# Last round of the second MLP: own places for four tiles of H, and the second half summed token tile by token tile

**Trace summary.** One profiled execution on the slowest core, in us unless ns is written; L12 is line 12 of the kernel. 1 busy time (PEld: TensorE's weight loads), 2 busy tenths in 40 slices (PEclk: granted clock), 3 DMA queues, 4 the chain that ended last, 5 costly groups with the idle time before them and its releaser, 6 DMA issues.

```text
span 795.8 us, 14067 instructions
## 1 busy us (share of the span) xinstructions
PE 770.9 (97%) x5553; PEld 742.5 (93%) x5553; DVE 551.6 (69%) x705; ACT 355.5 (45%) x963; POOL 278.5 (35%) x248
## 2 busy tenths in 40 slices
PE   8999999999999999899999999999999999999995
PEld 7899899999989999889999999999999999899994
DVE  5677878899948999867977057656676564844561
ACT  4777675363665363654363567542124110511112
POOL 6666722447822558435444322445000000000000
PEclk9999999999999999999999999999999999999999
DMA  8991420040510140510100223240022001210002
GB/s 176 269 279 53 98 61 1 16 99 1 130 30 1 46 100 1 130 31 1 45 13 19 80 74 90 81 135 1 2 80 80 1 1 26 82 52 2 1 1 79
DMA packets 53137, 49.07 MB, mean 62 GB/s; under 512 B 23784, under 2 KB 45064, under 8 KB 52304
## 3 DMA queue, kind: packets, MB, share of 16 engines
q1 hardware_dynamic: 50500, 47.45, 22.0%
q10 hardware_dynamic: 2572, 0.73, 0.4%
HBM read 36.81 MB, written 10.32 MB: 59 GB/s over the span
## 4 chain that ended last, share of the span: by engine, by line
PE 74%; DVE 15%; DMA 3%; ACT 3%; SPq 2%; issue 1%; ACTq 0%; DVEq 0%
PE PS L780 22%; PE PS L782 22%; PE PS L781 22%; DVE qk L1601 3%; SPq L629 2%; DVE sc L1548 2%; DVE tmp L1589 2%; DVE tmp L1539 2%; PE PS L822 1%; PE PS L1027 1%; DMA out<-late 1%; PE PS L805 1%; DMA qk<-q 1%; DVE prs L1624 1%; DMA WOr<-k 1%
## 5 line engine op out<-in xcount | busy, mean ns | idle before, releaser
L2184 POOL TENSOR_TENSOR G<-g,G 128x288 fp32r<-128x288 f32 x128 | 148.9, 1164 | 216.9 <-ACT G L1285 216.6
L780 PE MATMUL PS<-G,WO 128*128 128x288 f32 x512 | 155.8, 304 | 1.8 <-DVE WO L1684 1.2
L781 PE MATMUL PS<-G,WO 128*128 128x288 f32 x512 | 151.7, 296 | 0.0
L782 PE MATMUL PS<-G,WO 128*128 128x288 f32 x512 | 151.4, 296 | 0.0
L780 PE MATMUL PS<-XS,WI 128*128 128x288 f32 x480 | 145.0, 302 | 0.0
L781 PE MATMUL PS<-XS,WI 128*128 128x288 f32 x480 | 141.4, 295 | 0.0
L782 PE MATMUL PS<-XS,WI 128*128 128x288 f32 x480 | 141.3, 294 | 0.0
L1280 ACT ACTIVATE PS<-PS 128x288 f32<-128x288 f32 x128 | 50.9, 397 | 133.1 <-PE PS L782 120.4
L780 PEld LDWEIGHTS PS<-G,WO 128*128 128x128 f32 x512 | 96.6, 189 | 4.8 <-issue 3.3
L781 PEld LDWEIGHTS PS<-G,WO 128*128 128x128 f32 x512 | 97.4, 190 | 0.0
L782 PEld LDWEIGHTS PS<-G,WO 128*128 128x128 f32 x512 | 97.1, 190 | 0.0
(11 more groups left out here) (238 smaller groups left out, 1579.9 us busy)
## 6 DMA issues: line engine op xcount, KB each, us to landing
x_scratch<-x2s SPq DMA_DIRECT2D x8, 576.0 KB, 4.1
late<-x_scratch SPq DMA_DIRECT2D x12, 384.0 KB, 3.8
out<-late SPq DMA_DIRECT2D x15, 256.0 KB
qk<-q SPq DMA_DIRECT2D x6, 576.0 KB, 5.0
qk<-k SPq DMA_DIRECT2D x3, 1152.0 KB, 7.7
vb<-v SPq DMA_DIRECT2D x3, 1152.0 KB, 8.0
WOr<-moe_w_out SPq DMA_DIRECT2D x6, 512.0 KB, 7.5
WIr<-moe_w SPq DMA_DIRECT2D x19, 128.0 KB, 2.3
```

Of the source, the lines that this page charges most:

```text
L780: mm(dst, wt(HI), xt_(HI), start=first, stop=False, skip_group_check=onto)
L781: mm(dst, wt(HI), xt_(LO), start=False, stop=False, skip_group_check=onto)
L782: return mm(dst, wt(LO), xt_(HI), start=False, stop=last, skip_group_check=onto)
L2184: Q.tensor_tensor(G[:, s % NGR, LO], g32[:, s % 2], G[:, s % NGR, HI].bitcast(f32), ALU.subtract).then_inc(g_ready, 1)
```

**Timings so far.**

| | before |
|---|---|
| median of 3 runs | 798.53 us (797.08 to 798.86) |
| the profiled execution's own time | 797.49 us |
| span of the profile | 795.8 us |
| TensorE matmul (PE) busy | 770.9 us, 97% of the span |
| VectorE (DVE) busy | 551.6 us, 69% |
| ScalarE (ACT) busy | 355.5 us, 45% |
| DMA, of the chain that ended last | 3% |
| DMA over the span | 49.07 MB, mean 62 GB/s |
| granted TensorE clock | 0.996 of full speed |

**Task.**

```python
def _moe2_ref(x, w1, w2, w3, w_out):       # x (2304, 512), w1..w3 (512, 768), w_out (768, 512)
    h = np.maximum(np.maximum(x @ w1, x @ w2), x @ w3)
    return (h @ w_out).astype(np.float32)

def reference(**kwargs):
    attn_out = _attn_ref(q, k, v)          # (4, 8, 576, 64)
    x = np.ascontiguousarray(attn_out.transpose(0, 2, 1, 3)).reshape(B * S, H * D)
    x = _moe_ref(x, moe_w_in, moe_w_out)   # relu(x @ w_in) ** 2 @ w_out
    return _moe2_ref(x, moe2_w1, moe2_w2, moe2_w3, moe2_w_out)
```

**Change tried.** The high and low parts of feature tiles 2 to 5 of the second half get places of their own in the last round, in room that the operands of the products M5 and M6 leave free. down2 in the last round stops after feature tile 1 of the second half and tiles 4 and 5 of the first; a new part, last_tiles, then takes token tile after token tile through feature tiles 2 to 5, the last one as a left and a right half of the columns, one after the other. ScalarE copies all sums of the last round, those of the first half after the last H tile; VectorE's two copies and ScalarE's store issue are gone, and SyncE issues every store, the left and the right half of the last tile as two.

```diff
--- before.py
+++ after.py
@@ -279,6 +279,16 @@
         u32 = late32[:, U_AT:R_AT]
         r32 = late32[:, R_AT:H32_AT].rearrange("p (r n) -> p r n", r=2)
         h32 = late32[:, H32_AT:H32_AT + NF2 * CT].rearrange("p (f n) -> p f n", f=NF2)
+
+
+        LAST_H_AT = X2_AT + 4 * 2 * KH * CT
+        last_H = late[:, LAST_H_AT:LAST_H_AT + 4 * 2 * CT].rearrange("p (f e n) -> p f e n", f=4, e=2)
+
+        def own_place(c, half, f):
+            return c == NRD - 1 and half and f >= 2
+
+        def h_place(c, half, f):
+            return last_H[:, f - 2] if own_place(c, half, f) else H[:, h_number(c, half, f) % 2]
 
 
         def out_place(n):
@@ -419,7 +429,8 @@
         c11_read, c12_read, c21_read, c22_read = (sem(n) for n in ("c11_read", "c12_read", "c21_read", "c22_read"))
         max12, max21, max22 = sem("max12"), sem("max21"), sem("max22")
         h_hi, h_ready = sem("h_hi"), sem("h_ready")
-        d_done, out_evac, last_evac = sem("d_done"), sem("out_evac"), sem("last_evac")
+        d_done, out_evac = sem("d_done"), sem("out_evac")
+        tile_done = sem("tile_done")
         out_stored = [sem("out_stored0"), sem("out_stored1")]
         last_stored = sem("last_stored")
         dve_step = sem("dve_step")
@@ -760,13 +771,13 @@
                         sp.dma_start(dst, from_).then_inc(out_stored[n % 2], 16)
 
             end = 2 * OT * NRD - OT
-            for n in range(end - OT, end + 1):
+            for n in range(end - OT, end + OT - 1):
                 sp.wait_ge(out_evac, n + 1)
                 for dst, from_ in out_moves(n):
                     sp.dma_start(dst, from_).then_inc(last_stored, 16)
-            for n, cols in ((end + 1, WHOLE), (end + 2, RIGHT)):
-                sp.wait_ge(last_evac, n - end)
-                for dst, from_ in out_moves(n, cols):
+            for i, cols in enumerate((LEFT, RIGHT)):
+                sp.wait_ge(out_evac, end + OT + i)
+                for dst, from_ in out_moves(end + OT - 1, cols):
                     sp.dma_start(dst, from_).then_inc(last_stored, 16)
             for n in range(2):
                 sp.wait_ge(out_stored[n], stored(end - OT - 2 + n))
@@ -1133,9 +1144,20 @@
                     for cols, to in ((LEFT, bk), (RIGHT, RING[c][0])) if split else ((WHOLE, bk),):
                         if f == 0 and cols == RIGHT:
                             block_free(SETS * (c + 1) - 1, 1)
-                        last = exact3(PS[:, to, :cols.stop - cols.start], lambda p: H[:, n % 2, p, P * t:P * (t + 1)],
+                        last = exact3(PS[:, to, :cols.stop - cols.start], lambda p: h_place(c, half, f)[:, p, P * t:P * (t + 1)],
                                       lambda p: WO2[:, f, p, cols], f == 0, f == NF2 - 1)
                     last.then_inc(d_done, 1)
+
+            def last_tiles():
+                c = NRD - 1
+                groups = [(t, WHOLE, SUM1[c][t]) for t in range(OT - 1)]
+                groups += [(OT - 1, LEFT, SUM1[c][OT - 1]), (OT - 1, RIGHT, RING[c][0])]
+                for t, cols, bk in groups:
+                    for f in range(2, NF2):
+                        pe.wait_ge(h_ready, h_number(c, 1, f) + 1)
+                        last = exact3(PS[:, bk, :cols.stop - cols.start], lambda p: h_place(c, 1, f)[:, p, P * t:P * (t + 1)],
+                                      lambda p: WO2[:, f, p, cols], False, f == NF2 - 1)
+                    last.then_inc(tile_done, 1)
 
             pe.wait_ge(ident_made, 1)
             for task in opening:
@@ -1210,8 +1232,9 @@
                     m4(s)
                     m3(s)
                     down2(c, 1, 0, range(early, OT))
-                    for half, f in H_ORDER[5:]:
+                    for half, f in H_ORDER[5:8] if c == NRD - 1 else H_ORDER[5:]:
                         down2(c, half, f)
+            last_tiles()
 
         @block.scalar
         def _(act):
@@ -1321,11 +1344,14 @@
                     act.wait_ge(max21, maxima(s + 1))
                 else:
                     act.wait_ge(c11_read, s + 1)
-                if n >= 2:
+                if own_place(c, half, f):
+                    act.wait_ge(product[M5], SETS * NRD)
+                    act.wait_ge(product[M6], SETS * NRD)
+                elif n >= 2:
                     act.wait_ge(d_done, OT * (n - 1))
                 if n == 0:
                     act.wait_ge(x2_stored, 16 * NCH)
-                A(H[:, n % 2, HI], h_source(half, f), ACT.Copy).then_inc(h_hi, 1)
+                A(h_place(c, half, f)[:, HI], h_source(half, f), ACT.Copy).then_inc(h_hi, 1)
 
 
             def bank(task):
@@ -1497,24 +1523,29 @@
                     h_hi_part(c, 1, 3)
                     if ahead:
                         x2_hi_part(c + 1, B21)
-                    read_out(c, 0, 0)
+                        read_out(c, 0, 0)
                     h_hi_part(c, 1, 4)
                     if ahead:
                         x2_hi_part(c + 1, T4)
-                    read_out(c, 0, 1)
+                        read_out(c, 0, 1)
                     h_hi_part(c, 1, 5)
-                    read_out(c, 0, 2)
                     if ahead:
+                        read_out(c, 0, 2)
                         for t in range(OT - 1):
                             read_out(c, 1, t)
-
-            end = 2 * OT * NRD - OT
-            read_out(NRD - 1, 1, 0)
-            act.wait_ge(d_done, OT * len(H_ORDER) * NRD)
-            A(out_place(end + 2)[:, LEFT], PS[:, SUM1[NRD - 1][OT - 1], :DM // 2], ACT.Copy).then_inc(out_evac, 1)
-            act.wait_ge(out_evac, end + 2)
-            for dst, from_ in out_moves(end + 2, LEFT):
-                act.dma_start(dst, from_).then_inc(last_stored, 16)
+                    else:
+                        for t in range(OT):
+                            read_out(c, 0, t)
+
+            def read_tile(i, to, bk):
+                act.wait_ge(tile_done, i + 1)
+                A(to, PS[:, bk, :to.shape[-1]], ACT.Copy).then_inc(out_evac, 1)
+
+            end = 2 * OT * NRD - 1
+            for t in range(OT - 1):
+                read_tile(t, out_place(end - OT + 1 + t), SUM1[NRD - 1][t])
+            read_tile(OT - 1, out_place(end)[:, LEFT], SUM1[NRD - 1][OT - 1])
+            read_tile(OT, out_place(end)[:, RIGHT], RING[NRD - 1][0])
 
         @block.vector
         def _(dve):
@@ -1923,7 +1954,8 @@
             def h_lo_part(c, half, f):
                 n = h_number(c, half, f)
                 dve.wait_ge(h_hi, n + 1)
-                V.tensor_tensor(H[:, n % 2, LO], h_source(half, f), H[:, n % 2, HI].bitcast(f32), ALU.subtract).then_inc(h_ready, 1)
+                to = h_place(c, half, f)
+                V.tensor_tensor(to[:, LO], h_source(half, f), to[:, HI].bitcast(f32), ALU.subtract).then_inc(h_ready, 1)
 
 
             def older(s, m, made, half, f):
@@ -2052,12 +2084,6 @@
                         for op in (T1, B21, T3, T4):
                             x2_lo_part(dve, V, c + 1, op)
 
-            last = 2 * OT * NRD - 1
-            dve.wait_ge(d_done, OT * len(H_ORDER) * NRD - 1)
-            V.tensor_copy(out_place(last - 1), PS[:, SUM1[NRD - 1][1], :]).then_inc(last_evac, 1)
-            dve.wait_ge(d_done, OT * len(H_ORDER) * NRD)
-            V.tensor_copy(out_place(last)[:, RIGHT], PS[:, RING[NRD - 1][0], :DM // 2]).then_inc(last_evac, 1)
-
         @block.gpsimd
         def _(pool):
             Q = nc.gpsimd
```

**Forecast.** The prediction took the end to be a backlog of stores after TensorE's last matmul. Last bytes near 791.8 instead of 795.2 us gave 3.4 us less: 795.1 us, range 793.6 to 797.0.

**After the run.** About level: a run takes 0.41% less time than it did.

| | before | after |
|---|---|---|
| median of 5 runs | 798.17 us (797.08 to 798.86) | 795.03 us (793.45 to 795.65) |
| ratio | 1 | 0.9959, 95% interval 0.9944 to 0.9975 |
| span of the profile | 795.8 us | 792.6 us |
| start of the last matmul | 787.34 us | 787.60 us |
| from there to the end of the span, called the tail here | 8.46 us | 5.00 us |

What follows compares the result with a forecast made beforehand.

Steps and rivals of the forecast that it cites:

- The last matmul stays near 787.5.: TensorE's end: number and shapes of the matmuls are kept, so the last one still starts near 787.5 us.
- H is ready before the tile-by-tile part needs it.: Last round: H copies stop waiting for a free place (1.09 us of ScalarE idle before one), ready before about 779.1.
- The reads of the sums: Last round: first half read at about 777.9 to 779.7, second at 782.0, 784.7 and 786.2, right half copied by 788.05.
- Some 0.95 MB instead of 0.53 MB have moved, 0.6 MB remain.: Output stores at 787.6 us: some 0.95 MB should have moved instead of 0.53 MB, leaving 0.6 MB.
- At 145 GB/s the last bytes near 791.8.: Store queue after the last matmul: 0.6 MB at 145 GB/s takes about 4.2 us, ending near 791.8 instead of 795.2.
- The sum, 3.4 us: Whole kernel: the forecast saving, 3.4 us less, with 2 to 4.7 us around it.
- The fear that early stores run alone at 50 to 60 GB/s: Early stores of the last round: running alone at 50 to 60 GB/s, they would make the saving less than 3.4 us.
- The strongest way to no gain: Stores bound by their own rate: 1.57 MB at 100 GB/s from about 779.5 end at 795.2; same time, chance 0.13.

**Why the prediction was right, and where it was off.**

The main cause. The end of the kernel is set by output stores that are still queued when TensorE's last matmul starts, and the change gets more of them away before it: it reads the last sum of the first half by 780.20 instead of 784.53 us, and the second half's tiles one after the other from 782.32 on instead of together from 786.25 on. Before, 1.07 MB moved after it and the span ended 8.46 us later; with the change 0.65 MB and 5.00 us. (The stretch from the start of the last matmul to the end of the span is called the tail.) Over the variants with the same store shape the tail grows in the order of the bytes left, though not in proportion: 0.48 MB 3.96 us (the change without the first half's stores), 0.65 MB 5.00 us (the change), 0.79 MB 7.0 us (own places for H alone) and 7.07 us (before, without the first half's stores), 1.07 MB 8.46 us (before), 1.28 MB 8.98 us (the change, but the first half's sums read only after the second half's first token tile). The two kernels with 0.79 MB stand high because all of it is issued around the last matmul and moves slowly at first, 0.09 MB in 2.1 us. When the stores went to 128 output rows in sequence and ran at twice the rate, the change's 3.46 us of the tail shrank to 0.71 us (3.64 to 2.93 us).

Point by point:

- "The last matmul stays near 787.5." It started at 787.60 after and 787.34 before, with the same 5553 matmuls and 771.2 against 770.9 us of TensorE busy time. Held.
- "H is ready before the tile-by-tile part needs it." ScalarE made the last five high parts from 775.56 to 777.74 and VectorE the low parts by 778.55; the tile-by-tile part began at 779.40 and waited for none. Held: the waits for a free place had cost no TensorE time, but they had held ScalarE's reads of the first half back.
- The reads of the sums, forecast at 777.9 to 779.7 for the first half and at 782.0, 784.7 and 786.2 for the second, came at 778.24 to 780.20 and at 782.32, 785.04 and 786.48, 0.3 to 0.5 us later each. The right half's read was forecast to end by 788.05 and ended at 788.29.
- "Some 0.95 MB instead of 0.53 MB have moved, 0.6 MB remain." 0.65 MB moved after the start of the last matmul, so 0.92 MB had gone. Held within 0.05 MB.
- "At 145 GB/s the last bytes near 791.8." They moved at about 791.7, and before the change at 794.9 rather than 795.2. The rate under load was more like 180 GB/s, but the last microsecond trails off, and the mean of both is what 145 had been taken from.
- The sum, 3.4 us, was measured as 3.2 us by the spans and 3.1 us by the medians; 795.1 us was forecast and 795.03 us measured. That the two are so close is in part luck: the forecast took 3.4 us from 798.53 us, the median of three runs, and over five runs the kernel before took 798.17 us.
- The fear that early stores run alone at 50 to 60 GB/s: in the middle stretch, after the first tile, the row shows 72 to 118 GB/s. It did not come so. What had run at 51 to 56 GB/s before was one tile alone: it crosses from one sequence to the next and is stored in two pieces of 4 by 16 rows, and by the bytes of the row nothing else moved from 784.0 to 785.6. In the change the next tile's store was issued at 780.73, before those pieces moved, in place of 784.56.
- The strongest way to no gain was that the stores are bound by their own rate, at 100 GB/s. Its mechanism is the one at work in both kernels; the rate was too low. It would have needed a slower queue or a later start, and it does come out that way when ScalarE reads the first half's sums only after the second half's first token tile: then the same order of sums and the same small last stores take 0.19% longer than before (0.09 to 0.28%).

What the prediction did not ask is why the rate is 150 to 200 GB/s. The DMA engines were 5 tenths busy in the tails before and after, and each store of a tile went to the output as 8 groups of 16 rows. With 128 rows in sequence, which then hold the values of other tokens, and the order of the work as before they were 9 tenths busy at 316 to 404 GB/s, and the tail was 3.64 us, 1.4 us less than that of the change; the time was 793.06 us against 797.34 us before, ratio 0.9950, which the times cannot tell from the change's 0.9959. The Trainium skill, "DMA: Bandwidth & Descriptors", section "Why a DMA increments its semaphore by 16 and not by 1", says that a DMA issued by SyncE or ScalarE is spread over the largest number of DMA engines, up to 16, that divides the slowest dimension of both sides. By that rule 8 by 16 rows use 8 engines and 128 rows use 16; the trace agrees, with 5 and 9 tenths of 16 engines busy. The packets agree as well: four stores leave 32 packets under 512 bytes in the one shape and 64 in the other, 8 and 16 a store. A third shape is in the kernel before, the tile in two pieces of 4 by 16 rows; while it alone moved, from 784.0 to 785.6 us, a quarter of 16 engines was busy and the rate was 52 GB/s:

```profile
...
q1 hardware_dynamic: 42, 0.08, 25.1%
...
```

Rows that lie apart are slower by themselves only in small part: the same four stores took 41.9 us of engine time as 8 by 16 rows and 34.9 us in sequence.

How the two parts of the change share the gain: the own places with the early reads, alone, took 1.5 us off the tail (8.46 to 7.0 us). The rest of the change, the sums token tile by token tile with all copies on ScalarE and all issues on SyncE, brought the other 2.0 us (7.0 to 5.0 us). The reading of it, argued from the traces and not tested apart, is that the second half's stores no longer come together at the end, where the own places alone needed 2.1 us to move the first 0.09 MB. The second part needs the first half's stores to be out of the way: with these issued from 783.07 on, 2.7 us later than before the change, the tail was 8.98 us. About 1 us of the changed kernel's tail is still due to the first half's stores (5.00 to 3.96 us without them).

**What to carry to other kernels.**

Before reordering the end of a kernel, sum the GB/s row from the last matmul on: if it holds more than the last tile, the end is likely a queue, and what counts then is how early the bytes are issued and how fast the queue drains, more than which store is last. Then look at the busy share of the DMA engines: a queue that drains with half of them idle points to the shape of the store, which here was worth more than the order (4.8 us against 3.5 us of the tail, one profile each). Whether the tokens can be laid out so that such a store puts them in their right rows was not tried. And when two ways of ending a kernel are compared, measure from the last matmul: its start moved by up to 1.2 us between the profiles.

**What the runs showed of the hardware.**

- A store of 256 KB to 8 by 16 rows of 2 KB ran with others mostly at 150 to 200 GB/s and took SyncE 0.60 us to issue; one to 128 rows in sequence ran at 316 to 404 GB/s and took 0.33 us.
- A quarter of 16 engines was busy, at 52 GB/s, while only stores to 4 by 16 rows moved.
- A store to 8 by 16 rows that starts on an empty queue is slow at first: with the second half's stores alone 0.09 MB moved in the first 2.1 us. A store to 128 rows in sequence moved at 386 GB/s from the second slice of 0.175 us on.
- With stores to 8 by 16 rows queued the issue itself was at times held up: 1.16 us for the last one before, 1.27 us for the fourth in the changed kernel, and 2.27 us for the sixth in the changed kernel with its first half's sums read some 4 us later, against 0.60 us. With rows in sequence none took over 0.38 us.
- 128 KB that meet an empty queue, 128 rows in sequence, landed 1.7 us after the issue. The Trainium skill, "DMA: Bandwidth & Descriptors", section "Anatomy of one DMA — SWDGE (gpsimd) path", puts the fixed part of a DMA issued by GpSimd at about 2.0 us; the store here is one of SyncE, and its 1.7 us, fixed part and movement, are the measured number.
- The mean granted clock was 0.985 (the one run of 804.30 us) to 0.998 over the runs of one kernel or another. It was not shown to explain the start of the last matmul: with the mean at 0.998 it was 786.86 us in one profile and 787.60 us in another.
